# Order of TensorE's work in an attention tile: transposes last, value products one tile later

## What was changed

In each tile the value products, and then hash or fold products, come ahead of the transposes instead of behind them. The value products of a half head start one tile later: tile 4 instead of tile 3, and tile 1 of the next head instead of its tile 0. The third part of the last head's first half then stands behind the loop. Scores stay first in the tile; no other engine's program is changed.

```diff
                     if t == 2 and h == 1:
 
                         pe.wait_ge(consts_ready, 1)
-                    transpose_probs(g)
+                    if t > HT:
+                        values(h, 0, t - HT - 1)
+                    elif t == 0 and h >= 1:
+                        values(h - 1, 0, 2)
+                    elif t >= 1 and h >= 1:
+                        values(h - 1, 1, t - 1)
                     if t == 1 and h + 1 < NH:
                         hash_bits(h + 1)
                     if t == 2 and h >= 1:
                         fold_half(h - 1, 0)
                     if t == 4 and h >= 1:
                         fold_half(h - 1, 1)
-                    if t >= HT:
-                        values(h, 0, t - HT)
-                    elif h >= 1:
-                        values(h - 1, 1, t)
+                    transpose_probs(g)
+            values(NH - 1, 0, 2)
             for part in range(3):
                 values(NH - 1, 1, part)
```

## The program it belongs to

```python
q_bucket = np.sum((q @ proj > 0) * powers, axis=-1)      # k_bucket in the same way
mask = q_bucket[:, :, :, None] == k_bucket[:, :, None, :]
scores = np.where(mask, scale * np.matmul(q, k.transpose(0, 1, 3, 2)), -1e9)
attn = np.exp(scores - np.max(scores, axis=-1, keepdims=True))
attn = attn / (np.sum(attn, axis=-1, keepdims=True) + 1e-09)
out = np.matmul(attn, v)
...
x = _moe_ref(x, w_in, w_out, s, b)       # g = s * relu(x @ w_in)**2 + b; g @ w_out
return _moe2_ref(x, w_gate, w_output_gate, w1, w2)
```

## Baseline

| what | value |
| --- | --- |
| time, median of 3 runs | 830.39 us (830.17 to 830.93) |
| time of the profiled execution, and its span | 829.97 us, 828.2 us |
| TensorE matmuls busy | 739.1 us, 89% of the span |
| VectorE, ScalarE, GpSimd busy | 454.9, 333.4, 194.8 us |
| mean granted TensorE clock | 0.967 of full speed |
| share of the last chain on TensorE, on VectorE | 76%, 13% |

### Profiler output for the unedited kernel

How to read it: one execution, slowest core, us unless ns; L and a number is a source line. 1 busy time by engine, 2 the same in 40 slices (tenths; PEclk the granted TensorE clock), 3 DMA queues, 4 the chain that set the end, 5 groups by cost and what they waited for, 6 DMA issues and landing times.

```text
span 828.2 us, 12656 instructions
## 1 busy us (share of the span) xinstructions
PE 739.1 (89%) x4092; PEld 660.0 (80%) x4093; DVE 454.9 (55%) x884; ACT 333.4 (40%) x650; POOL 194.8 (24%) x208
## 2 busy tenths in 40 slices
PE   2799999599999878899999999999936989999994
PEld 1688888588888868888998998898834868888883
DVE  3888888488888856921741471273063584222221
ACT  1776777377677753510321241142003452112110
POOL 4544554434455206200000000000001131211111
PEclk9999999799999999899999999999977999999998
DMA  6724254913321100010010001000027460111110
GB/s 159 185 74 135 73 149 116 257 54 88 83 72 53 61 20 2 1 51 26 1 39 25 13 0 51 26 1 4 22 74 258 152 241 14 38 51 38 38 49 26
DMA packets 28378, 58.41 MB, mean 71 GB/s; under 512 B 5295, under 2 KB 10159, under 8 KB 27824
## 3 DMA queue, kind: packets, MB, share of 16 engines
q1 hardware_dynamic: 25936, 50.51, 20.6%
q0 software_dynamic: 2400, 7.34, 2.6%
HBM read 44.08 MB, written 9.96 MB: 65 GB/s over the span
## 4 chain that ended last, share of the span: by engine, by line
PE 76%; DVE 13%; issue 4%; ACT 3%; DMA 1%; SPq 1%; POOL 0%; DVEq 0%; ACTq 0%; POOLq 0%
PE ps L1166 51%; PE ps L1211 6%; DVE pt_lo L712 5%; PE ps L1225 4%; DVE neg_max L698 3%; PE ps L1182 3%; PE ps L1239 3%; PE ps L1199 2%; PE ps L1200 2%; ACT pt_hi L1017 2%; PE ps L1324 1%; PE ps L1409 1%; PE ps L1385 1%; DVE row_bias L704 1%; PE ps L1278 1%
## 5 line engine op out<-in xcount | busy, mean ns | idle before, releaser
L1017 ACT ACTIVATE pt_hi<-ps 128x384 fp32r<-128x384 f32 x192 | 83.9, 489 | 72.5 <-PE ps L1211 70.5
L698 DVE TENSOR_REDUCE neg_max<-ps 128x1 f32<-128x768 f32 x96 | 91.0, 948 | 35.5 <-PE ps L1200 35.3
L1005 ACT ACTIVATE probs<-ps,row_bias,row_scale 128x768 f32<-128x768 f32 x96 | 95.4, 994 | 24.4 <-DVE row_bias L704 23.9
L712 DVE TENSOR_TENSOR pt_lo<-ps,pt_hi 128x768 fp32r<-128x768 f32 x96 | 91.4, 952 | 13.9 <-ACT pt_hi L1017 13.3
L1211 PE MATMUL ps<-ident,probs 128*128 128x128 f32 x576 | 80.5, 276 | 19.1 <-DVE pt_lo L712 18.8
L1166 PE MATMUL ps<-x_hi,w_in_hi 128*128 128x384 f32 x256 | 88.8, 347 | 6.4 <-DVE x_lo L764 3.6
L1211 PEld LDWEIGHTS ps<-ident,probs 128*128 128x128 f32 x576 | 65.6, 142 | 34.7 <-issue 22.1
L1166 PE MATMUL ps<-x_hi,w_in_lo 128*128 128x384 f32 x256 | 87.3, 341 | 0.0
L1166 PE MATMUL ps<-x_lo,w_in_hi 128*128 128x384 f32 x256 | 87.3, 341 | 0.0
L1199 PE MATMUL ps<-k,q 128*128 128x384 f32 x192 | 66.8, 348 | 16.8 <-issue 10.0
L1166 PE MATMUL ps<-w_sb,xe_hi 128*128 (+1 forms) x224 | 74.4, 414 | 5.4 <-DVE xe_lo L937 2.8
(11 more groups left out here) (185 smaller groups left out, 1400.0 us busy)
## 6 DMA issues: line engine op xcount, KB each, us to landing
w_raw<-in_moe_w SPq DMA_DIRECT2D x12, 1024.0 KB, 7.8
q_raw<-in_q SPq DMA_DIRECT2D x32, 192.0 KB, 4.1
k_raw<-in_k SPq DMA_DIRECT2D x32, 192.0 KB, 4.2
w_in_raw<-in_moe_w_in SPq DMA_DIRECT2D x4, 1024.0 KB, 6.8
w_out_raw<-in_moe_w_out SPq DMA_DIRECT2D x1, 4096.0 KB, 16.2
v_nat<-in_v SPq DMA_DIRECT2D x16, 192.0 KB, 2.5
q<-q SPq DMA_DIRECT2D x16, 192.0 KB, 2.9
x_pairs<-x_pair SPq DMA_DIRECT2D x8, 384.0 KB, 2.4
```

The costliest lines, as they stand in the source:

```text
L698: nc.vector.tensor_reduce(neg_max[:, m], banks(2 * (g % 2), 2), AX.XY, ALU.max, negate=True).then_inc(stats_step, 1)
L712: nc.vector.tensor_tensor(pt_lo[:, c, :, cols].rearrange(halves, a=2), banks(4, 2).rearrange("p a (k n) -> p a k n", n=P), pt_hi[:, c, :, ...
L1005: nc.scalar.activation(probs[:, m, :].rearrange("p (c n) -> p c n", c=2), banks(2 * m, 2), ACT.Exp, bias=row_bias[:, m:m + 1], scale=row_s ...
L1017: nc.scalar.activation(pt_hi[:, c, a * HT:(a + 1) * HT, x * P:(x + 1) * P], ps[:, 4 + a, 0:HALF].rearrange("p (k n) -> p k n", n=P), ACT.C ...
```

## Timing with the edit

Run time went up by 2.4%.

| | before | after |
| --- | --- | --- |
| time, median | 830.29 us (830.17 to 830.93, 4 runs) | 851.18 us (848.73 to 851.66, 4 runs) |
| ratio to before, 95% interval | | 1.0242 (1.0228 to 1.0255) |
| profiled execution, and its span | 829.97 us, 828.2 us | 848.73 us, 847.0 us |
| mean granted TensorE clock | 0.967 | 0.971 |

The changed kernel is 20.9 us slower. The granted clock is no worse.

A forecast was written before the change was run, and what follows sets the result against it. It took TensorE's own work and the ring through the transpose banks to bound an attention tile. Waits of 1.05 + 0.15 less 0.35 credit, near 0.8 us a head over 14 or 15 heads, added 12 us: 842 us, range 835 to 850.

The forecast's parts named there:

- the order itself would cost little: Attention stage: the changed order on TensorE adds no work and leaves the cycle through the transpose banks unshortened.
- the direction: Whole kernel: slower with chance 0.84, same 0.07, faster 0.09.
- the ring: Attention tiles: transposes, pt_hi, pt_lo, next transposes through one pair of banks; about 2.6 us in plain tiles, not shortened.
- The fold's wait: After tile 1's transposes: the first fold waits for VectorE to read the hash, so TensorE stands some 1.05 us a head.
- The wait for the placed bits: Next head's first scores, reached about 7.0 us after tile 1's transposes, wait for transfers: 0 to 0.4 us more, 0.15 summed.
- The credit: Attention stage: scores come earlier, so VectorE's maximum stops waiting after hash and fold tiles; 0.3 to 0.4 us a head gained.
- The sum: Net loss per attention head: 1.05 + 0.15 - 0.35, near 0.8 us, times 14 or 15 heads: 12 us.
- The other side: VectorE runs ahead, plain tiles shorten from 2.6 to 2.1 to 2.4 us, hiding the stall: about 824 us; faster 0.09.

## Looking back

### Why the prediction was wrong in its size

**The main cause.** The kernel is 20.9 us slower because the next head's hash products moved ahead of tile 1's transposes while VectorE still reads them behind that tile's pt_lo (its last step on the transposed exponentials), 2.31 us after those transposes start. TensorE then stands twice in the usual head: 1.05 us before the first fold (products on the output of the head before, in the same bank of PSUM as the hash, which VectorE has not yet read), and 0.43 us before the next head's first scores, which need the bits placed by DMA. With VectorE's reading moved ahead of pt_lo and TensorE's order left as changed, the kernel took 828.48 us instead of 851.18.

**That the order itself would cost little, and the direction.** The prediction said that the ring (transposes, pt_hi, pt_lo, next transposes, through one pair of banks) stays as it is and the new waits decide. That held: a plain tile went from 2.60 to 2.54 to 2.57 us, and the forecast of a slower kernel was right.

**The fold's wait.** The prediction had the first fold wait 1.05 us a head for VectorE's reading of the hash. Measured, the fold comes 3.12 us after tile 1's transposes, against 2.07 with the bits read first: 1.05 us. The products restart 0.09 us slower, so the tile grew by 1.14 us (3.87 against 2.73).

**The wait for the placed bits: the step that failed most.** For the wait of the next head's first scores the prediction allowed 0 to 0.4 us a head and put 0.15 into its sum. Measured: tile 3 to 4 took 3.19 us after and 2.76 with the bits read first, so 0.43 us a head. The bits have a floor of their own: the last of four transfers is issued 5.41 us after tile 1's transposes, and whatever stands before them the scores start 2.04 us behind that issue, at 7.45 (at 7.45 also with the first fold moved one tile later), while TensorE would be there at about 7.00 (tile 3's transposes at 6.40, and 0.60 more as where nothing waits). The prediction had both numbers, 7.0 and "7.0 to 7.5", and took a value in the lower half of its 0 to 0.4 us instead of asking how tight the kernel before was: there the usual head started these scores 2.12 to 2.18 us behind the last issue, a slack of about 0.1 us over 2.04. The Trainium skill, page "DMA: Bandwidth & Descriptors", section "Anatomy of one DMA — SWDGE (gpsimd) path", puts the fixed cost of a DMA at about 2.0 us, independent of its size; the 2.04 us from issue to use of an 18 KB transfer in this case lies close to it, though these transfers are issued by SyncE and not by GpSimd, whose path that section describes.

**The credit.** What a head gains by the new order apart from the waits was put at 0.35 us, the way from a head of 17.07 us in the kernel before to 16.7 us. That head was an exception: 11 of the heads with index 1 to 14 took 16.79 to 16.84 us. With the bits read first most heads took 16.60 to 16.67 us, so the changed order gives about 0.2 us a head. The 16.7 us were nearly right; the head chosen to compare them with made the credit too large.

**The sum.** 1.05 + 0.15 - 0.35 = 0.85 us a head was forecast; 1.14 + 0.43 - 0.2 = about 1.4 us came. The missing 0.09, 0.28 and 0.15 us, times 15 heads, are 8 us, most of the way from 842 to 851; rounding 0.85 to 0.8 cost almost another one. The range ended at 850.

**The other side.** The prediction's strongest way to a faster kernel was VectorE running ahead until plain tiles take TensorE's own 2.1 to 2.4 us. They took 2.54 us even with both waits gone: with VectorE reading the bits first, TensorE's transposes still waited for pt_lo 36 times, 13.2 us in all, so the ring holds them there. Of VectorE's 35.5 us of waiting for scores 18.5 were left in that kernel, and its idle time ahead of pt_lo grew from 13.9 to 32.6 us; idle time moved from one wait to the next in the same engine.

**What stays open.** Head 7, in which the 4 MB load of w_out runs, took 27.59 us before, 29.51 after and 29.80 with the bits read first. In the last case one half of the 2.2 us arises ahead of the next head's first scores: the last transfer of the bits was issued at 149.99 us of the span, against 149.98 before, but the scores started at 161.55 instead of 160.31. Why was not isolated. The other half arises behind them, 9.55 us to the next head's tile 0 against 8.42 (9.69 after), in a stretch that begins at a granted clock of 0.50; how much of it comes from that clock was not isolated either. Nor could the 1.7 us lead of the kernel with bits first over the one before be found in the attention: in the traces its stage takes 263.30 us against 262.94. Head 7 loses 2.2 us there and head 0 another 0.55, its first transposes taking 1.48 us instead of 0.82; the other heads gain 2.4.

### What to carry to other kernels

When a producer moves earlier, look at where its reader stands in the reader's own program: an engine that runs in order reads the product no sooner than its place there allows, and everything that needs the reader's result comes closer to it. Follow each reader down to its last consumer, since two waits on the same late value hide one behind the other, and taking away the first alone brought nothing here (853.74 us against 851.18). Read the usual period over all repetitions before crediting a gain, and ask of each transfer how much slack it had; here it was 0.1 us. Two extra pieces of work in one interval of a ring can cost more than one in each of two, as with the hash alone put back, where hash and fold between two blocks of transposes cost most of 0.54 us a head.

### What the runs showed of the hardware

- A transfer of 18 KB was of use to TensorE 2.04 us after its issue began, in the changed kernel, with the hash put back and with the fold moved (2.03 to 2.10 us in all three, over all their heads but one). The exception is the head with the 4 MB load, where the scores started over 10 us behind that issue.
- ScalarE, VectorE and GpSimd take their instructions strictly in the order of the program, says the Trainium skill, page "PSUM — Partial Sum Buffer", section "Engine vs sequencer instructions". For VectorE the trace of the changed kernel agrees: with the hash done about 238.5 us of the span and VectorE idle for 0.90 us ahead of pt_lo, the bits behind pt_lo still started at 240.76.
- In head 7 of the kernel before TensorE had no product from about 151.5 to 160.3 us of the span, waiting for the transfers beside the 4 MB load. The granted clock was 1.00 up to 154 us and 0.50, the lower of its two levels (1.2 GHz), from 156 to 164 us; the first transposes behind the wait took 1.48 us instead of 0.82.
- The first product behind a block of transposes has a record of 0.42 us, the others 0.34 (at full clock). After the change these are the scores instead of the value products (mean of L1199 from 348 to 386 ns, of L1225 on pt_hi from 376 to 343), so the cost moved with the order and did not grow.
